# A tenth matrix pass with 64 weight columns in a fused convolution and two-MLP kernel

**Trace summary.** How to read it: one execution, slowest core, us unless ns; L and a number is a source line. 1 busy time by engine, 2 the same in 40 slices (tenths; PEclk the granted TensorE clock), 3 DMA queues, 4 the chain that set the end, 5 groups by cost and what they waited for, 6 DMA issues and landing times.

```text
span 1242.1 us, 17152 instructions
## 1 busy us (share of the span) xinstructions
PE 1200.9 (97%) x5344; PEld 984.4 (79%) x5344; DVE 1037.4 (84%) x1696; ACT 825.1 (66%) x1473; POOL 50.9 (4%) x40
## 2 busy tenths in 40 slices
PE   2899999999999999999999999999999999999998
PEld 1677778888888888888888888888888888888886
DVE  8999998889888887988879898798978889767764
ACT  2686576675857667586665857667576775757654
POOL 5321300000000000000000000000000000000000
PEclk9999999999999999999999999999999999999999
DMA  6201110101001010010100001010010000000000
GB/s 186 97 28 69 36 36 13 36 14 33 17 1 36 13 36 14 0 44 4 36 14 33 16 0 36 14 36 13 0 49 1 1 14 1 13 1 1 13 1 26
DMA packets 13650, 32.03 MB, mean 26 GB/s; under 512 B 1280, under 2 KB 7424, under 8 KB 13568
## 3 DMA queue, kind: packets, MB, share of 16 engines
q1 hardware_dynamic: 13568, 31.19, 7.4%
HBM read 24.89 MB, written 6.29 MB: 25 GB/s over the span
## 4 chain that ended last, share of the span: by engine, by line
PE 86%; DVE 11%; ACT 2%; issue 1%; DMA 0%; POOL 0%; DVEq 0%; SPq 0%; ACTq 0%; POOLq 0%
PE hidden L361 42%; PE sum_tail L376 8%; PE sum_main L374 8%; PE sum_tail L379 8%; PE sum_main L378 8%; PE sum_main L375 8%; DVE act_lo L662 3%; DVE mixed L617 2%; DVE act_full L689 2%; DVE product L612 1%; PE turned L392 1%; DVE curve L671 1%; DVE act_full L674 1%; DVE result L612 1%; PE turned L406 1%
## 5 line engine op out<-in xcount | busy, mean ns | idle before, releaser
L505 ACT ACTIVATE act_hi<-act_full 128x512 fp32r<-128x512 f32 x512 | 322.9, 631 | 269.7 <-DVE act_full L674 231.1
L662 DVE TENSOR_TENSOR act_lo<-act_full,act_hi 128x512 fp32r<-128x512 f32 x512 | 356.2, 698 | 85.4 <-ACT act_hi L505 76.1
L378 PE MATMUL sum_main<-act_lo,down_hi 128*128 128x512 f32 x512 | 200.6, 392 | 8.0 <-DVE act_lo L662 8.0
L374 PE MATMUL sum_main<-act_hi,down_hi 128*128 128x512 f32 x512 | 205.1, 401 | 0.0
L361 PE MATMUL hidden<-in_hi,up_hi 128*128 128x512 f32 x512 | 201.7, 394 | 1.0 <-DVE act_full L689 0.7
L361 PE MATMUL hidden<-in_lo,up_hi 128*128 128x512 f32 x512 | 200.4, 391 | 0.5 <-DVE in_lo L624 0.5
L361 PE MATMUL hidden<-in_tail,up_tail_lo 128*128 128x512 f32 x512 | 200.4, 391 | 0.0
L361 PE MATMUL hidden<-in_tail,up_tail_hi 128*128 128x512 f32 x512 | 200.4, 391 | 0.0
L361 PE MATMUL hidden<-in_hi,up_lo 128*128 128x512 f32 x512 | 200.3, 391 | 0.0
L376 PE MATMUL sum_tail<-act_hi,down_tail 128*128 128x512 f32 x512 | 199.9, 390 | 0.0
L375 PE MATMUL sum_main<-act_hi,down_lo 128*128 128x512 f32 x512 | 199.9, 390 | 0.0
(11 more groups left out here) (58 smaller groups left out, 1117.8 us busy)
## 6 DMA issues: line engine op xcount, KB each, us to landing
x_win<-in_x SPq DMA_DIRECT2D x14, 960.0 KB
out<-result SPq DMA_DIRECT2D x16, 384.0 KB, 2.3
raw_down<-in_moe_w_out SPq DMA_DIRECT2D x8, 384.0 KB, 4.2
raw_up<-in_moe_w_in SPq DMA_DIRECT2D x8, 256.0 KB, 3.1
raw_up_tail<-in_moe_w_in SPq DMA_DIRECT2D x16, 128.0 KB, 3.4
x_win<-in_x SPq DMA_DIRECT2D x2, 945.0 KB
logits<-in_weight_gen SPq DMA_DIRECT2D x16, 112.0 KB, 2.0
x_win<-in_x SPq DMA_DIRECT2D x2, 3.0 KB
```

What stands on the lines that cost most here:

```text
L374: nc.tensor.matmul(main[:, :], down_hi[m][:, q, :], hi[:, :], start=first, stop=False)
L378: nc.tensor.matmul(main[:, :], down_hi[m][:, q, :], lo[:, :], start=False, stop=final)
L505: nc.scalar.activation(act_hi[q % 4][:, :], act_full[q % 2][:, :], ACT.Copy).then_inc(act_hi_ready, 1)
L662: nc.vector.tensor_tensor(act_lo[q % 4][:, :], act_full[q % 2][:, :], act_hi[q % 4][:, :].bitcast(FP32), ALU.subtract).then_inc(act_lo_rea ...
```

**Old kernel.**

| what | value |
|---|---|
| time, median of 3 runs | 1243.44 us (1242.83 to 1244.33) |
| the profiled execution's span | 1242.1 us |
| PE (TensorE matmul) busy | 1200.9 us, 97% |
| PEld (TensorE weight load) busy | 984.4 us, 79% |
| DVE (VectorE) busy | 1037.4 us, 84% |
| ACT (ScalarE) busy | 825.1 us, 66% |
| share of PE in the chain that ended last | 86% |

**Computes.**

```python
w = softmax(weight_gen, axis=-1)                  # B=2, S=4096, H=8, K=7
x = einsum('bshk,bskhg->bshg', w, x_unfolded)     # (B*S, 192) after a reshape
h = x @ moe_w_in                                  # (8192, 2048)
g = where(h >= 1, h, where(h <= -1, 0, (h + 1)**2 / 4))
x = g @ moe_w_out                                 # (8192, 192)
h = x @ moe2_w_in
g = h - tanh(h)
out = g @ moe2_w_out                              # (8192, 192)
```

**Patch.** In the down passes of a chunk, the product of the low activations with the tail weights used all 128 columns of `down_tail`. It now uses the first 64 (the high parts of the weights) and adds to partitions 0 to 63 of `sum_tail` only. The product of low activations with low tail weights is no longer computed. In a phase's last chunk the pass of the high activations with the tail weights, still 128 columns, comes after this pass, so that it ends the accumulation over all partitions; in the other 15 chunks the order is as it was.

```diff
                 nc.tensor.matmul(main[:, :], down_lo[m][:, q, :], hi[:, :], start=False, stop=False)
-                nc.tensor.matmul(tail[:, :], down_tail[m][:, q, :], hi[:, :], start=first, stop=False)
+                if not final:
+                    nc.tensor.matmul(tail[:, :], down_tail[m][:, q, :], hi[:, :], start=first, stop=False)
                 pe.wait_ge(act_lo_ready, n + 1)
                 nc.tensor.matmul(main[:, :], down_hi[m][:, q, :], lo[:, :], start=False, stop=final)
-                nc.tensor.matmul(tail[:, :], down_tail[m][:, q, :], lo[:, :], start=False,
-                                 stop=final).then_inc(down_done, 1)
+
+                last = nc.tensor.matmul(tail[0:TAIL, :], down_tail[m][:, q, 0:TAIL], lo[:, :], start=False, stop=False)
+                if final:
+                    last = nc.tensor.matmul(tail[:, :], down_tail[m][:, q, :], hi[:, :], start=False, stop=True)
+                last.then_inc(down_done, 1)
```

**Estimate beforehand.** The prediction took TensorE to bound the kernel where the change acts; with the shorter load hidden, the stream unchanged and no new wait, the terms summed to zero: 1243.4 us, with a range of 1237 to 1287 us.

**After the run.** Change in run time: +0.68%.

The kernel with the change takes 1251.74 us (median of 5 runs, 1250.63 to 1253.25), against 1243.33 us before: a ratio of 1.0068, with a 95% interval from 1.0055 to 1.008. It is slower by 8.4 us, 16.4 ns a chunk if spread over all 512. Of the kernel before, one of the 13 runs that were made beside the first four experiments took 2660.38 us in a slow state; it is left out of the ratios, and without it their median would be 1243.6 us and not 1243.93.

A forecast was written before the change was run, and what follows sets the result against it.

The forecast's parts named there:

- What bounds the kernel, and that a delay is paid in full 512 times: TensorE, always busy from 400 to 550 us, is the limit; any change in one pass's length counts once per chunk.
- That the new order in a phase's last chunk costs nothing: In a phase's last chunk the swap adds no wait: act_lo's wait already stood before the tenth pass; passes equal; zero.
- A shorter load under the same pass saves nothing: In the tenth pass, halved weight columns shorten a load already hidden under a pass of 227 ns; saving zero.
- the sum is zero: Over the whole kernel, the load and the last chunk's order change nothing: 1243.4 us, chance 0.42 of within 0.2%.
- The bound on it: A load of 128 columns needs at most 110 ns, taken from four transposes in 0.44 us, load and stream together.
- The strongest way to slower: Going to 64 columns and back, loads can't be hidden: 85 ns a chunk, 44 us, 1287 us; chance of slower 0.34.
- The ways to gain: In the tenth pass, time above streaming falls with the columns: half 3.4 us, all 6.9 us; chance of faster 0.24.
- the 13 ns above streaming: In each pass, the part of its 0.227 us start-to-start time beyond 213 ns for streaming 512 elements at 2.4 GHz.

The follow-up runs named there:

- the first four experiments: Against the kernel before: only the last chunk's order changed, 1244.53 us; 96 columns in the tenth pass, 1258.13; three narrow passes side by side, 1256.6; or apart, 1259.06.

**Why the prediction was wrong.**

The prediction was no change, 1243.4 us; measured was 1251.74, a ratio of 1.0068 (1.0055 to 1.008), inside its range of 1237 to 1287 us, but slower by clearly more than the noise where no change was its main statement.

**What bounds the kernel, and that a delay is paid in full 512 times: right, but for the count.** TensorE is busy for all of the 150 us from 400 to 550 us at full granted clock, before and after, with 676 passes before and 671 after. But in the first 194 us it is busy for only 158.39, and the first 64 chunks lie there; the other 447 up to the last one carry 8.3 us, all of the loss, 18.7 ns each.

**That the new order in a phase's last chunk costs nothing: right within the noise.** In that order the wait for the low activations stands behind two down passes and not three, and 2 of the 32 such waits show in the trace of the change, 0.35 us together. With the order changed and all 128 columns kept the kernel took 1244.53 us against 1243.93, ratio 1.0006 (0.9997 to 1.0016).

**"A shorter load under the same pass saves nothing", and the sum is zero: the step that failed.** The first half was right: the load fell from 188 to 134 ns, stayed hidden, and nothing was gained. (The bound on it was not: a load of 128 columns was to need at most 110 ns, and its own row lasts 188. It still fits under 227.) The mistake was to count durations alone and to take the distance of 226.7 ns between passes as a property of one pass. In these traces it is the distance at which a row of passes of 128 columns by 512 elements settles. **The main cause of the 8.4 us is that the narrow pass throws TensorE's passes out of this distance, and that it and the passes behind it are late until they have settled again:** from the narrow pass to the next it is 235.5 ns and not 227.2, and the three unchanged passes behind it take 1.5, 5.1 and 3.6 ns more, 18.7 ns a chunk over the 447 chunks in which TensorE hardly waits. Three runs show that it isn't a fixed price of fewer columns. With 96 columns in that pass the loss was larger than with 64, 14.2 us. With 64 columns in nearly all passes, where half of their outputs are left out, a pass took 230 ns, 3 ns more than wide ones, and the loss was 12.3 us. And with all 128 columns but 448 streamed elements in that pass, 26.7 ns of work were taken away, and the four wide passes behind gave 17 ns back; the kernel gained 2.9 us.

The trace of before already had the sign of it. The prediction used the transposes for another purpose, the length of a load, and didn't look at the passes behind them. Behind a block of four transposes, timeline of matmuls, kernel before:

```profile
607.40 0.60 PE L392 MATMUL turned<-identity,mixed 128*128 128x128 f32 x4
607.75 0.48 PE L374 MATMUL sum_main<-act_hi,down_hi 128*128 128x512 f32 x1
608.07 0.40 PE L375 MATMUL sum_main<-act_hi,down_lo 128*128 128x512 f32 x1
608.30 0.40 PE L376 MATMUL sum_tail<-act_hi,down_tail 128*128 128x512 f32 x1
608.53 0.40 PE L378 MATMUL sum_main<-act_lo,down_hi 128*128 128x512 f32 x1
608.77 0.39 PE L379 MATMUL sum_tail<-act_lo,down_tail 128*128 128x512 f32 x1
...
610.15 0.39 PE L374 MATMUL sum_main<-act_hi,down_hi 128*128 128x512 f32 x1
```

From 608.07 to 610.15 there are nine passes in 2.08 us, 231 ns each, though all are wide and wait for nothing; the 0.39 of a quiet pass often reads 0.40. The starts in whole ns show the wake in detail. Of the 34 blocks of transposes from 250 to 900 us, 26 are followed by five slow steps and 8, as here, by nine. In both the last four are 236, 228, 232 and 231 ns, give or take one, and then it is 226 or 227 again. A chunk of the change that has no transposes near it has these same four steps from its narrow pass on, and with 448 elements they stand behind the short pass. It is the same wake, and the trace of before gives its size: 20 ns and more for one disturbance.

**The strongest way to slower, a load that can't be hidden on a switch of tile width, 85 ns a chunk and 1287 us: the side was right, mechanism and size were not.** The loss is 16.4 ns a chunk over all 512. The narrow load still starts with the pass before it (601.53 both). Three narrow passes of ten lost 12.7 us side by side, with 512 stretches of them, and 15.1 us apart, with 1408: nearly three times the switches for 2.5 us. And the run with the shorter stream has the delays with no switch of columns at all.

**The ways to gain, 3.4 or 6.9 us if the 13 ns above streaming went with the columns: nothing of that.** With 64 columns in nearly all passes the distance rose by 3 ns; it didn't fall. The Trainium skill ("TensorE: Matmul & The Clock Gate", Back-to-back issue gap) puts the isolated gap of a matmul at the full clock at its elements over 2.4 plus 2.5 ns, about 216 ns for 512. The passes here differ from that: the steady distance is 226.7 ns, and the measurement decides.

**What stays open.** Why a pass of another size delays others isn't shown. The loads of 128 columns keep their 188 ns and start within 4 ns of the pass before them in the wake too, so their rows don't show what falls out of step. That 96 columns cost more than 64, with chunks that take 2.28 and 2.32 us in turn, would fit an alignment of two streams and not a sum of prices, but this is argued and not shown. Nor is it known why rows of narrow passes alone don't settle and take 230 ns on average; being unlike its neighbours is thus not the whole condition. No run had nearly all passes with 448 elements, which would say whether only rows of 128 columns by 512 elements settle.

**What to carry to other kernels.**

In a stream of equal matmuls that bounds a kernel, look at the distance from start to start before you make one of them smaller. Fewer weight columns save nothing where the load is hidden, and they can cost: here 19 ns a chunk for 64 columns less in one pass of ten, and 30 ns for 32 less, where TensorE hardly waits. Even a cut that does save time in its own pass (28 ns by streaming 448 elements) has to be priced with its wake, here 17 ns in the next four passes. And a price per pass is paid only in chunks in which that engine is the limit, here 448 of 512. The cheapest place to find the wake is the trace of the kernel as it is, behind whatever already breaks the row.

**What the runs showed that was not expected.**

- 96 weight columns are worse than 64: ratio 1.0115 (1.0089 to 1.014) against 1.0068 (1.0055 to 1.008).
- Half of the weight columns in nearly all passes make the kernel slower, 1256.31 against 1244.02 us, with TensorE's weight loads busy for 93.58 of 150 us and not 124.06. The steady stretch of that run, busy time of TensorE, its weight loads, VectorE, ScalarE and GpSimd, then granted clock, DMA share and GB/s:

```profile
400.00:550.00 150.00, 150.00 (x669) 93.58 (x668) 126.75 (x213) 100.94 (x181) 0.00 (x0) 1.00 0.06 20
```

- A pass with 448 streamed elements shortens its own distance by 27.6 ns, all of the 26.7 ns of its 64 elements at 2.4 GHz, and the kernel gains 5.7 ns a chunk (2.9 us over 512).
- The wake is nearly the same each time: behind a narrow pass, a short pass and the transposes alike, steps of 236, 228 or 229, 232 or 233 and 231 ns lead back to 226 or 227.
